# Routed blocks 0 and 1 wait for a count read from a table, in a three-stage kernel (attention, routed experts, dense layer)

## The edit

- A table `need_tab` is made from the first expert's count after the first three batches (before the last router adds to it): for block 0 and block 1, whether the count exceeds 128 (256) rows. If it does, the block waits for the 30 scatters of the first three batches and for no pad; if it does not, for all 39 scatters and 8 pads. From block 2 on all are waited for. POOL waits for the 30 before it issues the last 9.
- The tables are made in another order: `row_tab` first, then the pads' rows, slots, weight sets, and the count per expert; the 7 operations that make `idx_all` go behind the split of block 0. The zeros for the pads are written before the last router, in `p_sb` instead of `e_sb`.
- All 8 pads are issued by SP.
- PE's warm-up matmuls (14, with no use of their results) and block 0 wait for three table signals, not for the scatters.
- Attention: in odd tiles ACT copies `pt` before `ot` (PE's waits are counted accordingly: the transposes of an even tile wait for `pt` alone). The router steps between tiles sit at tiles 22 to 28 and 33 to 35 instead of 24 to 29 and 35 to 37.

```diff
--- before.py
+++ after.py
@@ -108,6 +108,7 @@
         done_tab = sb("done_tab", [P, NE], U32)
+        need_tab = sb("need_tab", [P, 4], U32)
         offs = sb("offs", [P, NE], F32)
@@ -161,11 +162,13 @@
         t_mul = p_sb[:, 1, 0:NE * (BLOCKS + 2)]
+        zeros = p_sb[:, 0, D:2 * D]
         b_eff = sb("b_eff", [P, BLOCKS + 2], F32, a)
...
         pad_f = sb("pad_f", [P, NE], F32, a)
+        late = sb("late", [P, 4], F32, a)
         pad_i = sb("pad_i", [P, NE], U32, a)
@@ -216,6 +219,7 @@
         LAST_BANK = [0, 1, 2, 3, T_BANK]
+        EARLY, ALL = 16 * 2 * NT * (NB - 1), 16 * (2 * NT * NB - 1)
         SUM_AT = P + 2 * NE
@@ -247,15 +251,15 @@
         G_DONE = GATE_AT + 2 * (NT - 1)
-        RANK_AT = G_DONE + 12
-        EXP_AT, GAP_AT = 24, 30
-        assert G_DONE <= EXP_AT + 1 and RANK_AT <= 36 and TILES == 40
+        RANK_AT = G_DONE + 10
+        EXP_AT, GAP_AT = 22, 29
+        assert G_DONE <= EXP_AT + 1 and RANK_AT <= 34 and TILES == 40
@@ -325,9 +329,9 @@
             sp.wait_ge(sm["pad_ready"], CREDIT + 2)
-            for e in range(1, NE, 2):
+            for e in range(NE):
                 row = sp.value_load(pad_i[0:1, e:e + 1], min_val=0, max_val=NE * ROWS - P)
-                sp.dma_start(x_routed[bass.ds(row, P), :], e_sb[:, 0, 0:D]).then_inc(sm["padded"], 16)
+                sp.dma_start(x_routed[bass.ds(row, P), :], zeros).then_inc(sm["padded"], 16)
             sp.wait_ge(sm["idx_made"], CREDIT + 1)
@@ -447,6 +451,7 @@
             pool.wait_ge(sm["idx_ready"], CREDIT + NB)
+            pool.wait_ge(sm["scattered"], EARLY)
             scatter(x_rows[(NB - 1) % 2], 0, 2 * KB, idx_last)
@@ -542,13 +547,13 @@
                         copy(gate_t[:, (t - PART_AT) // 2, :], ps[:, O_BANK, 2 * P:3 * P], "gate_ev")
+                    copy(pt[:, at % 3, :, 0:r], ps[:, T_BANK, :].rearrange("p (k r) -> p k r", k=KB)[:, :, 0:r], "ev_done")
                     if at > 2 and at % 2 == 1:
...
                         copy(ot[:, NT, :], ps[:, O_BANK, P:2 * P], "ev_done")
-                    copy(pt[:, at % 3, :, 0:r], ps[:, T_BANK, :].rearrange("p (k r) -> p k r", k=KB)[:, :, 0:r], "ev_done")
@@ -581,14 +586,13 @@
-            act.wait_ge(sm["pad_ready"], CREDIT + 2)
-            for e in range(0, NE, 2):
-                row = act.value_load(pad_i[0:1, e:e + 1], min_val=0, max_val=NE * ROWS - P)
-                act.dma_start(x_routed[bass.ds(row, P), :], e_sb[:, 0, 0:D]).then_inc(sm["padded"], 16)
-
-
-            def load_x(b):
+
+
+            def load_x(b, rows_in=None, pads_in=None):
                 row = act.value_load(row_tab[0:1, bass.ds(b, 1)], min_val=0, max_val=NE * ROWS - P)
+                if rows_in is not None:
+                    act.wait_ge(sm["padded"], CREDIT + pads_in)
+                    act.wait_ge(sm["scattered"], rows_in)
                 for c in range(NQ):
@@ -623,14 +627,21 @@
-            act.wait_ge(sm["tab_done"], CREDIT + 4)
-            act.wait_ge(sm["scattered"], 16 * (NB * NT * 2 - 1))
-            act.wait_ge(sm["padded"], CREDIT + 16 * NE)
-            load_x(0)
+            def load_early(b):
+
+                rows_in = act.value_load(need_tab[0:1, b:b + 1], min_val=EARLY, max_val=ALL)
+                pads_in = act.value_load(need_tab[0:1, 2 + b:3 + b], min_val=0, max_val=16 * NE)
+                load_x(b, rows_in, pads_in)
+
+            act.wait_ge(sm["need_made"], CREDIT + 1)
+            act.wait_ge(sm["tab_done"], CREDIT + 1)
+            load_early(0)
             x_high(0)
-            load_x(1)
+            load_early(1)
             relu(0)
             x_high(1)
+            act.wait_ge(sm["scattered"], ALL)
+            act.wait_ge(sm["padded"], CREDIT + 16 * NE)
             load_x(2)
@@ -717,7 +728,7 @@
             STEPS, RANK_STEP = 15, 12
-            STEPS_AT = {24: [0], 26: [1, 2], 27: [3, 4, 5], 28: [6, 7, 8], 29: [9, 10], 35: [12, 13], 36: [11], 37: [14]}
+            STEPS_AT = {22: [0], 23: [1], 24: [2], 25: [3, 4], 26: [5, 6], 27: [7, 8], 28: [9, 10], 33: [12, 13], 34: [11], 35: [14]}
@@ -872,6 +883,11 @@
+            link(nc.vector.tensor_scalar(late[:, 0:2], bnum[:, 0:2], 1.0, float(P), ALU.add, ALU.mult))
+            link(nc.vector.tensor_scalar(late[:, 2:4], late[:, 0:2], offs[:, 0:1], None, ALU.is_gt))
+            nc.vector.tensor_scalar(need_tab[:, 0:2], late[:, 2:4], float(ALL - EARLY), float(EARLY), ALU.mult, ALU.add)
+            nc.vector.tensor_scalar(need_tab[:, 2:4], late[:, 2:4], float(16 * NE), None, ALU.mult).then_inc(sm["need_made"], 1)
+            link(nc.vector.memset(zeros, 0.0))
             dve.wait_ge(sm["gate_done"], CREDIT + NB * NT)
@@ -884,9 +900,6 @@
             NBK = BLOCKS + 2
-            link(nc.vector.memset(e_sb[:, 0, 0:D], 0.0))
-            link(nc.vector.tensor_scalar(pad_f[:, :], offs[:, :], lane[:, 0:1], None, ALU.add))
-            nc.vector.tensor_copy(pad_i[:, :], pad_f[:, :]).then_inc(sm["pad_ready"], 2)
             link(nc.vector.tensor_tensor(n_tok[:, :], offs[:, :], region[:, :], ALU.subtract))
@@ -897,18 +910,6 @@
-            link(nc.vector.tensor_tensor(move[:, :], ends[:, :], n_blk[:, :], ALU.subtract))
-            link(nc.vector.scalar_tensor_tensor(out=move[:, :], in0=move[:, :], scalar=float(P), in1=region[:, :],
-                                                op0=ALU.mult, op1=ALU.subtract))
-            mv = t_mul[:, 0:NB * NT * NE].rearrange("p (t e) -> p t e", e=NE)
-            for k in range(2):
-                link(nc.vector.tensor_tensor(mv, picks[k][:, :, :], move[:, :].unsqueeze(1).to_broadcast([P, NB * NT, NE]),
-                                             ALU.mult))
-                link(nc.vector.tensor_reduce(t_cmp[:, 0:NB * NT], mv, AX.X, ALU.add))
-                of_k = spots[:, :, k:k + 1, :].rearrange("p b k j -> p (b k) j")
-                link(nc.vector.tensor_tensor(of_k, of_k, t_cmp[:, 0:NB * NT].rearrange("p (b j) -> p b j", b=NB), ALU.add))
-            nc.vector.tensor_copy(idx_all[:, :, :, :], spots[:, :, :, :].rearrange("p b k j -> p b j k"))\
-              .then_inc(sm["idx_made"], 1)
             link(nc.vector.tensor_scalar(b_tmp[:, 0:1], ends[:, NE - 1:NE], 1.0, None, ALU.subtract))
@@ -924,10 +925,15 @@
             nc.vector.tensor_copy(row_tab[:, :], b_tmp[:, :]).then_inc(sm["tab_done"], 1)
+            link(nc.vector.tensor_scalar(pad_f[:, :], offs[:, :], lane[:, 0:1], None, ALU.add))
+            nc.vector.tensor_copy(pad_i[:, :], pad_f[:, :]).then_inc(sm["pad_ready"], 2)
             link(nc.vector.tensor_tensor(mul_, cmp_, alternate[:, :].unsqueeze(1).to_broadcast([P, NBK, NE]), ALU.mult))
...
             nc.vector.tensor_scalar(wset_tab[:, :], b_exp[:, :], 1.0, None, ALU.add).then_inc(sm["tab_done"], 1)
+            link(nc.vector.tensor_tensor(move[:, :], ends[:, :], n_blk[:, :], ALU.subtract))
+            link(nc.vector.scalar_tensor_tensor(out=move[:, :], in0=move[:, :], scalar=float(P), in1=region[:, :],
+                                                op0=ALU.mult, op1=ALU.subtract))
@@ -975,6 +981,15 @@
             x_low(0)
+            mv = t_mul[:, 0:NB * NT * NE].rearrange("p (t e) -> p t e", e=NE)
+            for k in range(2):
+                link(nc.vector.tensor_tensor(mv, picks[k][:, :, :], move[:, :].unsqueeze(1).to_broadcast([P, NB * NT, NE]),
+                                             ALU.mult))
+                link(nc.vector.tensor_reduce(t_cmp[:, 0:NB * NT], mv, AX.X, ALU.add))
+                of_k = spots[:, :, k:k + 1, :].rearrange("p b k j -> p (b k) j")
+                link(nc.vector.tensor_tensor(of_k, of_k, t_cmp[:, 0:NB * NT].rearrange("p (b j) -> p b j", b=NB), ALU.add))
+            nc.vector.tensor_copy(idx_all[:, :, :, :], spots[:, :, :, :].rearrange("p b k j -> p b j k"))\
+              .then_inc(sm["idx_made"], 1)
             dve.wait_ge(sm["xlo_done"], CREDIT + 1)
@@ -1111,7 +1126,7 @@
                     if u is not None:
-                        pe.wait_ge(sm["ev_done"], CREDIT + evicted(2 * u + 3) + 1)
+                        pe.wait_ge(sm["ev_done"], CREDIT + evicted(2 * u + 4))
                         back([beside(at)[:, a, SUM_AT:SUM_AT + DH] for a in range(2)], u)
@@ -1125,7 +1140,7 @@
                     at = b * TILES + t
-                    pe.wait_ge(sm["ev_done"], CREDIT + evicted(at))
+                    pe.wait_ge(sm["ev_done"], CREDIT + evicted(at) - (at % 2 == 0 and at > 0))
                     for k in range(KB):
@@ -1164,7 +1179,7 @@
                     if route and PART_AT <= t <= PART_AT + 2 * (NT - 1) and (t - PART_AT) % 2 == 0:
-                        pe.wait_ge(sm["ev_done"], CREDIT + evicted(b * TILES + t - 1) + 1)
+                        pe.wait_ge(sm["ev_done"], CREDIT + evicted(b * TILES + t))
                         gate_parts(ps[:, O_BANK, 2 * P:3 * P], b - 1, (t - PART_AT) // 2)
@@ -1242,9 +1257,7 @@
-            pe.wait_ge(sm["tab_done"], CREDIT + 4)
-            pe.wait_ge(sm["idx_ready"], CREDIT + NB)
```

(4 more changed lines are left out.)

## The program it belongs to

```python
# 1. attention: q, k, v are (4, 8, 576, 64) float32
scores = q @ k.T / sqrt(64)
scores = where(scores >= rowmax(scores) - tau, scores, -1e9)
p = exp(scores - rowmax(scores)); p /= p.sum(-1) + 1e-9
x = (p @ v)                      # as (2304, 512)
# 2. routed experts: 8 experts, top 2 of each row
noisy = x @ w_gate + log1p(exp(x @ w_noise)) * noise      # (2304, 8)
top2, weights = two largest, softmax of the two
out[row] += weight * (relu(x[row] @ w1[e]) @ w2[e])       # (512 -> 1024 -> 512)
# 3. dense layer
h = out @ w_in                                            # 512 -> 2048
result = where(h > 0, h, exp(min(h, 0)) - 1) @ w_out      # 2048 -> 512
```

## Baseline

| what | value |
| --- | --- |
| time, median of 3 runs (lowest to highest) | 1360.13 us (1357.36 to 1362.05) |
| the profiled execution's own time | 1362.71 us |
| its span in the profile | 1361.1 us |
| mean granted TensorE clock | 0.98 of full speed |
| busy, share of the span | PE 93%, PEld 77%, DVE 68%, ACT 34%, POOL 31% |
| the chain that ended last, by engine | PE 73%, DVE 11%, DMA 8%, issue 3%, POOL 3%, ACT 1% |
| PE, busy tenths in 40 slices of 34 us | 4999989899847999999999999998799999999999 |
| PE clock granted, tenths in the same slices | 9999999999978999999999999999899999999999 |

### Profiler output for the unedited kernel

How to read it: one execution, slowest core, us unless ns; L and a number is a source line. 1 busy time by engine, 2 the same in 40 slices (tenths; PEclk the granted TensorE clock), 3 DMA queues, 4 the chain that set the end, 5 groups by cost and what they waited for, 6 DMA issues and landing times.

```text
span 1361.1 us, 24677 instructions
## 1 busy us (share of the span) xinstructions
PE 1262.9 (93%) x7661; PEld 1051.6 (77%) x7662; DVE 926.9 (68%) x2161; ACT 464.9 (34%) x871; POOL 416.8 (31%) x367
## 2 busy tenths in 40 slices
PE   4999989899847999999999999998799999999999
PEld 3778778678735887787877878876699999989897
DVE  4887887887964989898898888944434343434332
ACT  2767667567621222222221212212132222222222
POOL 6544455454142324415144251404510101010000
PEclk9999999999978999999999999999899999999999
DMA  6645545556044464756547566406310101101000
GB/s 192 182 141 162 160 147 155 161 159 187 10 151 148 144 194 145 242 191 191 185 154 233 185 201 199 153 31 209 109 44 26 38 31 32 37 23 46 24 0 24
DMA packets 86380, 171.67 MB, mean 126 GB/s; under 512 B 11184, under 2 KB 38064, under 8 KB 86320
## 3 DMA queue, kind: packets, MB, share of 16 engines
q0 software_dynamic: 25776, 79.70, 18.2%
q1 hardware_dynamic: 28432, 67.31, 15.8%
q10 hardware_dynamic: 32112, 23.87, 6.0%
HBM read 143.28 MB, written 27.53 MB: 125 GB/s over the span
## 4 chain that ended last, share of the span: by engine, by line
PE 73%; DVE 11%; DMA 8%; issue 3%; POOL 3%; ACT 1%; ACTq 1%; DVEq 0%; POOLq 0%; SPq 0%
PE ps L1131 5%; PE ps L1303 5%; PE ps L1285 5%; PE ps L1301 5%; PE ps L1286 5%; PE ps L1302 5%; PE ps L1287 5%; DMA xb<-x_routed 5%; PE ps L1240 4%; PE ps L1242 4%; PE ps L1227 4%; PE ps L1229 4%; PE ps L1241 4%; PE ps L1228 4%; PE ps L1152 4%; PE ps L1120 3%
## 5 line engine op out<-in xcount | busy, mean ns | idle before, releaser
L953 DVE STREAM_TRANSPOSE ps<-ps 32x256 f32<-32x256 f32 x656 | 305.0, 465 | 13.5 <-PE ps L1229 3.3
L396 POOL TENSOR_TENSOR w_lo<-w_raw,w_hi 128x1024 fp32r<-128x1024 f32 x80 | 191.9, 2405 | 199.5 <-DMA w_hi<-chunks 128.3
L804 DVE TENSOR_REDUCE row_max<-ps 128x1 f32<-128x576 f32 x160 | 120.7, 754 | 62.7 <-PE ps L1121 61.5
L1240 PE MATMUL ps<-w_hi,ht_hi 128*128 x344 | 137.9, 401 | 8.0 <-DVE ht_lo L962 8.0
L532 ACT ACTIVATE e_sb<-ps,stat,exp_scale 128x576 f32<-128x576 f32 x160 | 133.6, 835 | 31.8 <-DVE stat L817 31.8
L1020 DVE TENSOR_SCALAR g_raw<-ex 128x384 f32<-128x384 f32 x96 | 38.3, 399 | 149.9 <-ACT ex L658 149.9
L1227 PE MATMUL ps<-w_hi,xb_hi 128*128 x344 | 136.8, 398 | 3.7 <-DVE xb_lo L946 3.7
L1242 PE MATMUL ps<-w_hi,ht_lo 128*128 x344 | 137.2, 399 | 0.0
L1229 PE MATMUL ps<-w_hi,xb_lo 128*128 x344 | 136.5, 397 | 0.0
L1241 PE MATMUL ps<-w_lo,ht_hi 128*128 x344 | 135.8, 395 | 0.0
L1228 PE MATMUL ps<-w_lo,xb_hi 128*128 x344 | 135.3, 393 | 0.0
(11 more groups left out here) (193 smaller groups left out, 2331.8 us busy)
## 6 DMA issues: line engine op xcount, KB each, us to landing
w_raw<-chunks SPq DMA_DIRECT2D x80, 512.0 KB, 3.8
w_hi<-chunks POOLq DMA_DIRECT2D x16, 2048.0 KB, 12.4
xb<-x_routed ACTq DMA_DIRECT2D x176, 64.0 KB, 2.7
y_routed<-y_sb ACTq DMA_DIRECT2D x43, 256.0 KB, 2.4
k_raw<-k SPq DMA_DIRECT2D x32, 288.0 KB, 3.3
q_pair<-q POOLq DMA_DIRECT2D x32, 288.0 KB, 4.0
k_hi<-k POOLq DMA_DIRECT2D x32, 288.0 KB, 4.8
w_hi<-chunks POOLq DMA_DIRECT2D x16, 512.0 KB, 6.2
```

Source lines behind the costliest of these rows:

```text
L396: nc.gpsimd.tensor_tensor(w_lo[:, col], w_raw[:, s, :], w_hi[:, col].bitcast(F32), ALU.subtract).then_inc(sm["chunk_lo"], 1)
L953: tr = nc.vector.transpose(ht[32 * c:32 * c + 32, :, rows], h_banks(par)[rows].rearrange("p n (k c i) -> p (n k) c i", c=4, i=32)[:, :, c, :])
L1240: pe.matmul(ps[:, Y_BANK, :], ht_hi[:, k, :], w_hi[:, at], start=(k == 0), stop=False)
```

## Expected

The prediction took one serial chain at the handover from attention to the experts, where PE idles 16.54 us, as the bound. It summed 1360.1 - 8.4 (handover) - 2.6 (attention) = 1349.1 us, predicting 1349, 8 times in 10 between 1343 and 1354.5 us.

## Measured

Run time went down by 0.92%.

| | before | after |
| --- | --- | --- |
| time, median (lowest to highest), 8 runs each | 1361.09 us (1356.81 to 1366.01) | 1348.94 us (1343.87 to 1352.68) |
| ratio, after to before | | 0.9908 (95% interval 0.9885 to 0.9930) |
| profiled execution's own time, its span | 1362.71, 1361.1 us | 1347.74, 1346.4 us |
| PE busy, share of span; mean granted clock | 93%, 0.98 | 94%, 0.982 |

The account below looks back on a forecast made before the run.

Parts of the forecast that it names:

- attention term: In attention: copying pt first in odd tiles and spreading the router's steps thinner together save 2.6 us.
- the waits that this can shorten total 4.5 us: In attention's odd tiles: pt copied first frees the transposes' bank 0.4 us sooner, shortening PE waits of 4.5 us in all.
- handover term: Between attention and the experts: block 0's first matmul starts 8.4 us earlier, at about 411.6 us, and all reaches the end.
- Its first part: At the handover: row_tab is ready at about 404.6, not 407.93 us; blocks 0 and 1 don't wait for the last scatters.
- the same 6.3 us plus some 0.4 us: From row_tab to block 0's first matmul: 6.3 us as before, some 0.4 us for three more register reads, ending at 411.3 us.
- from there PE is busy throughout, so the 8.4 us should reach the end whole: After block 0's start, in the experts: PE never idles, so the whole 8.4 us comes off the time.
- feared way to the other side: In attention: later ot copy holds the product's bank, 0.2 us in 80 tile pairs, 16 us; slower by over 0.3%: chance 0.04.

## Afterwards

### Why the prediction held in its total and missed in its parts

**The main cause is the order of two copies in attention.** With nothing else changed, copying the transposed weights (pt) ahead of the product (ot) in odd tiles, and letting PE's next transposes wait for pt alone, took the kernel from 1362.05 to 1353.97 us (ratio 0.9928, interval 0.9907 to 0.9949): 9.8 us by the ratio and 8.1 by the medians, where the whole change gave 12.5 and 12.2. With the copies still swapped but those transposes waiting for both copies, it took 1362.61 us against 1359.57 (ratio 1.0014, 0.9991 to 1.0038), and nothing clear of noise was left. So the gain is neither pt reaching the product with v sooner nor the later ot; it is one bank, written by the transposes of every tile, for which PE waited one copy of ot (0.38 us) too long in every second tile. PE was the tightest engine of that cycle (76.3 of 86.0 us busy in batch 0) and about half of these delays reached the time: 20 of them in batch 0 make 7.6 us, and the batch became 3.8 us shorter. The first 40 tiles took 85.5 to 86.0 us in the four kernels whose transposes waited for both copies, and 82.1 to 83.0 us in the four where they did not.

**The attention term was mis-sized: 2.6 us predicted for copies and router steps, 9.8 us measured for the copies alone and 1.6 for the steps alone (0.9988, 0.9965 to 1.0011: not clear of nothing).** The step that failed was "the waits that this can shorten total 4.5 us". That number was the list of PE's waits that name ACT's pt copy, and it is no upper bound. The profile puts most of this idle time down to "issue" before the weight load of the transposes: 22.4 us before, 13.5 after, 12.4 with the copies alone, and 21.4 again when both were waited for. An upper bound is the delay times its uses: 80 odd tiles with 0.38 us each, the length of an ot copy, make 30 us, of which a third came.

**The handover term (from the last router's index to block 0's first matmul) was mis-sized: 8.4 us predicted, 5.6 us at the first matmul, and 3.9 us in the time (ratio 0.9971, 0.9949 to 0.9992, for the handover alone).** Its first part was right. The row table comes 3.66 us sooner after the last index (9.49 to 5.83 us), where 3.33 were predicted. Block 0 did not wait for the last scatters, as its rows were there: its load went out at 397.44 us, before the last scatter was issued at 399.90. (Block 1's went out at 405.92, which shows nothing either way.) What failed was "the same 6.3 us plus some 0.4 us" from there to the first matmul; it took 10.15 us (394.92 to 405.07), 3.5 us more than 6.7. The first two points below hold the excess; the third came on top, behind the first matmul:

- ACT read three numbers into registers instead of one, after the table was ready. The load went out 2.5 us after the table, where it had gone out 0.6 us after the last scatter. So the prediction's 0.4 us for the added reads, which no row of before shows, was 1.9 us. The two added reads stand between 395.0 and 396.5 us in the profile of the changed kernel (instructions of ACT's queue: duration in ns, lowest/median/highest, and first and last start in us):

```profile
L632 ACTq TENSOR_LOAD <-need_tab x2: 508/560/613, 395.0 to 403.5; - x2
L633 ACTq TENSOR_LOAD <-need_tab x2: 285/404/523, 395.9 to 404.3; - x2
L592 ACTq TENSOR_LOAD <-row_tab x44: 281/284/435, 396.5 to 879.8; - x44
```

  With the reads moved ahead of the wait for the table the load went out 1.1 us after it, 1.4 us sooner.
- The load took 5.30 us instead of 3.39; pads and scatters are now under way beside it. With the pads held back it took 4.48 us; the other 1.1 us are unexplained.
- PE's clock. The prediction had the warm-up matmuls end with the start of block 0, after 4.73 us. They took 5.92 us, almost all at half clock (granted 0.50 in their first 4.5 us), and PE then stood idle for 2.44 us; block 0 and block 1 each ran partly at half clock. From the first matmul to block 0's second half (its product with `w2`) it took 17.61 us, against 14.49 before. That is 3.1 us of the 5.6 given back at once; in the one trace with the reads moved ahead (14.52 us) it did not happen. So "from there PE is busy throughout, so the 8.4 us should reach the end whole" left out PE's clock; how much it took from the time stays open, as the interval of the handover's gain, 1.1 to 6.9 us, holds both 2.5 and 5.6 us. The Trainium skill says in "TensorE: Matmul & The Clock Gate", section "What's actually happening", that the clock is at half or full rate and nothing between; the trace agrees, as short stretches are granted 0.50 or 1.00 but for those that hold a switch. The same page of the Trainium skill gives, in its section "Wait — 56ns, not 53.3ns?", 426.7 ns from one matmul of 512 columns to the next at half rate and 215.7 ns at full. The chain that ended last in the changed kernel (start, us, what), in block 0, agrees at half rate with 0.43 us; at full rate these matmuls are slower than that figure, with 0.23 to 0.24 us:

```profile
407.48 0.43 PE ps L1242
407.91 0.43 PE ps L1243
408.34 0.43 PE ps L1244
...
409.67 0.23 PE ps L1242
409.90 0.24 PE ps L1243
410.14 0.24 PE ps L1244
```

**The feared way to the other side, a later ot copy that holds the product's bank and costs 16 us, did not come.** With the copies alone swapped all 12 executions (1348.67 to 1355.57 us) were faster than the fastest of 29 before (1356.03); in the program the product is written there again only two tiles later.

**The total held by luck, as two errors went against each other:** 8.8 us too little for attention (2.6 against 9.8 + 1.6) and 4.5 us too much for the handover (8.4 against 3.9). The three parts measured alone add up to 15.3 us by the ratios (13.3 by the medians), and together they gave 12.5 (12.2), where 11.0 were predicted; each measured value has an interval of about 3 us to either side, so whether the parts add up is not resolved.

### What to carry to other kernels

Where one engine empties two buffers in turn, let it first empty the one whose refill the busiest engine does next, and make the wait count that buffer alone; both halves are needed. Bound such a change by uses times the delay of each (here a third of that came), not by the waits in its name: idle time before a weight load that is put down to "issue" can be a wait on that very buffer. When a serial wait is cut, read all numbers into registers ahead of the last wait, price each transfer beside those that now run with it, and look at the granted clock behind PE's warm-up: what is gained ahead of the first matmul can be lost behind it.

### What the runs showed that was not expected

- Half-clock stretches of PE cost 1.6 to 3.1 us at the handover and come or stay away with small shifts: from block 0's first matmul to its second half the eight kernels took either 14.5 us (before, with the router steps alone moved, and changed with ACT's reads ahead) or 16.1 to 17.6 us (the other five). A shorter idle time between warm-up and block 0 is not simply better: it was 1.59, 1.33 and 1.74 us in the first three, but 0.65 and 1.06 us in the two at 16.1 us (block 0 at full clock, part of block 1 at half), and 2.4 to 2.5 us in the three at 17.5 to 17.6 us. Each is one execution, so that the idle time is the cause is not shown.
- The same shows in attention. Its last three batches ran at a granted clock of 0.95 to 1.00, and the third batch of three kernels with the same attention code took 88.64 us at 1.00 and 90.23 and 92.66 us at 0.96. This moves single traces of one code by more than the router steps are worth.
- Behind block 0's second half nothing was changed, yet from there to the end the profiled executions took 926.58 us before and 923.72 after, and 923.5 to 926.9 us in all eight, not sorted by the change (the copies alone are at the low end, the handover alone at the high one). One difference in the first pair: before, PE stood idle for 7.81 us until 974.38 us and ran the next 5 us at 0.50; after, it stayed at 1.00 there. So the 14.7 us between the two profiled spans are 14.96 at the first matmul, less 3.12 to block 0's second half, and 2.86 that are none of the change's doing as far as the traces show.
- One read of a number into a register of ACT took 0.28 us in most cases and up to 0.61 us at the handover; why it was longer there was not found.
